# Position bias on one bank: the engine takes the longer side of a tile, GpSimd copies the shorter side backwards from it

## The chip, the cores and the metric

The kernel runs on one core of one Trainium2 chip. The metric is the device time of one execution in microseconds (us), as the median of several runs. The program is one launch, written engine by engine, with semaphores between the engines.

## What is computed

Attention with a learned position bias, and two feed-forward layers behind it. The change touches the bias alone, which depends on the two positions only:

```
scores = q @ k.T / sqrt(64)                     # 4 batches x 8 heads x 576 x 576
rel    = |i - j|
x      = log1p(rel) / log1p(max(i, 1))
h      = relu(x * w1 + b1)                      # 32 hidden values for each (i, j)
scores = scores + (h @ w2)[head, i, j]          # the bias
attn   = softmax(scores) @ v
x = max(attn @ w1, attn @ w2, attn @ w3) @ w_out        # 2304 x 512, 768 wide
x = (sigmoid(x @ w_gate) * (x @ w_val)) @ w_out         # 1536 wide
```

For a row i the bias depends on |i - j| alone: the row is the same function of the distance to the left and to the right of the diagonal, cut at different lengths.

## The kernel before, in words

**Tiles of the bias.** `PositionBias` makes the bias in 36 tiles (index t) of 16 query rows with 8 heads each, 128 partitions in all. A tile has distances up to `ahead - 1` to the right and `back - 1` to the left (`reach`, L122), with `ahead + back = 592`; the longer of the two is `width` (L127). For a tile, VectorE makes three of the four operands of the hidden layer (`maxima`, L217, line L221), ScalarE the fourth (`relu`, L237, line L241), and TensorE multiplies them with the weights into four groups of 32 partitions (`sum`, L256, line L272). The flush then scales each row, adds a constant and writes the tile from PSUM to one of eight buffers `bias_out` in SBUF (`flush`, L160): by ScalarE in L247 (`take_scalar`) or by VectorE in L227 (`take_vector`). SyncE stores it to HBM (`store`, L180, line L185).

**Two ways to lay a tile down.** Tiles below `ONE` = 18 (and all of the first stage) have two banks of PSUM: TensorE writes both sides in their final order, 591 columns. Tiles 18 to 35 have a single bank, `made.one`, the fourth bank of `score_all`. TensorE sums only the `width` distances (0 to w - 1), and the flush writes the row out of them with two instructions: the left side read backwards (d = back - 1 down to 0), and the right side read forwards; the side that is not the longer one leaves the distance 0 out. The sum of tile t waits for the flush of tile t - 1 (L258), as they use the same bank.

**The order of the work.** The order is written out by hand. Tiles 0 to 11 (`PRE` = 12) are made ahead of attention. From then on each attention step s (from -3 on) carries two tiles, 12 + 2(s + 3) and the next, up to tile 35 in step 8 (`bias_steps`, L378). The single-bank tiles 18 to 35 thus lie in the nine steps 0 to 8; in the text these are the first to the ninth step. In such a step the engines do, in program order:
- TensorE (L726): scores of step s + 3 (L683; from step 12 on in another form, L690), sum of the first tile, transposes of the probabilities of step s (L651), sum of the second tile, product with v of step s - 1 (L714).
- ScalarE (L612): output of step s - 2 (L598), two exps of step s + 2 (L578), flush of the first tile, fourth operand of tile t + 2 (L241), flush of the second tile where VectorE doesn't take it, copies of the transposed halves (L585, L588, L590), fourth operand of tile t + 3.
- VectorE (L555): reciprocals of step s + 1 (L531), scores plus bias with the row minimum of step s + 3 (L523), maxima of tile t + 2, copy of the transposed half (L537, L540), flush of the second tile if it is 19, 21, 25, 27, 31 or 33 (`on_vector`, L149), maxima of tile t + 3. Tiles 23, 29 and 35 are flushed by ScalarE.
- GpSimd (L501): norm of step s + 1, which multiplies the probabilities by the reciprocals (L493), once the reciprocals are there; then the epsilon add of step s + 2 (L487). Its later work (`ahead.gpsimd`) starts at attention unit 4, after this stretch.
- SyncE (L449): store of the first tile, then in some steps loads of v, keys and queries, store of the second tile, and loads of bias rows back from HBM (`load_bias`, L324), one of them in every fourth step behind a wait for all stores so far (`wait_stored`, L192, its waits at L29).

A flush waits until the store of the tile eight before it has landed, as it reuses its buffer.

Of the kernel before, what the change touches and what calls it, by code (L numbers as in the profile page):

```python
# [31 lines left out]
class Space:  # L32


    def __init__(self, nc, ctx, prefix):
        self.nc, self.ctx, self.prefix = nc, ctx, prefix

    def ps(self, name, shape):
        return self.ctx.enter_context(self.nc.psum_tensor(self.prefix + name, shape, F32))

    def sem(self, name):
        return self.ctx.enter_context(self.nc.semaphore(self.prefix + name))
# [9 lines left out]
class PositionBias:  # L52
# [14 lines left out]
    def __init__(self, nc, ctx, S, HEADS, HID, hidden, logs, bias_dram, early):  # L67
        space = Space(nc, ctx, "pb_")
        sem = space.sem
        carried = early.carried  # L70
        self.nc, self.S, self.early = nc, S, early
        self.hidden, self.logs = hidden, logs
        self.G = G = P // HID
        self.ROWS = ROWS = G * 4
        self.TILES = TILES = S // ROWS
        self.EDGE = S % P // ROWS
        self.ORDER = (*range(TILES - self.EDGE, TILES), *range(TILES - self.EDGE))
        self.BLK = G * HEADS
        self.BANK = 512
        self.OUTS = carried.OUTS  # L80
        self.rows_of = bias_dram.rearrange("h (s i) m -> s i h m", i=ROWS)
        free = carried.CHUNKS[0]

        def sb(name, shape):
            nonlocal free
            free += (shape[1] + 7) // 8 * 8
            return carried.place("pb_" + name, shape, free - (shape[1] + 7) // 8 * 8)

        self.log = sb("log", [P, S + 5 * TILES])
        self.hid = sb("hid", [P, 2 + self.BLK])  # L90
        self.dist, self.rowl = self.log[:, 0:S], self.log[:, S:S + 4 * TILES]
        self.invr = self.log[:, S + 4 * TILES:S + 5 * TILES]
        self.heads = self.hid[:, 2:2 + self.BLK]
        self.u = sb("u", [P, S])
        self.off = sb("off", [P, 4 * TILES])
        self.noff = sb("noff", [P, 4 * TILES])
        self.head_c = sb("head_c", [P, 1])
        self.first = sb("first", [P, 1])
        self.unit = [[sb(f"unit{e}{v}", [P, S]) for v in range(4)] for e in range(2)]
        self.outb = [carried.outb[:, (S + ROWS) * i:(S + ROWS) * (i + 1)] for i in range(self.OUTS)]  # L100
        with ExitStack() as own:
            ps = Space(nc, own, "pb_").ps
            self.pairs = [ps(f"acc{i}", [P, 2, self.BANK]) for i in range(self.ACCS)]
        self.one = None

        self.log_loaded = sem("log_loaded")
        self.hid_loaded = sem("hid_loaded")
        self.u_done = sem("u_done")
        self.off_done = sem("off_done")
        self.noff_done = sem("noff_done")  # L110
        self.const_ps = sem("const_ps")
        self.cleared = sem("cleared")
        self.table_loaded = sem("table_loaded")
        self.const_ready = sem("const_ready")
        self.max_done = sem("max_done")
        self.relu_done = sem("relu_done")
        self.summed = sem("summed")
        self.act_flushed = sem("act_flushed")
        self.dve_flushed = sem("dve_flushed")
        self.stored = early.bias_stored  # L120

    def reach(self, t):  # L122
# [37 lines left out]
    def flush(self, engine_op, t):  # L160

        ahead, back = self.reach(t)
        w, invr = self.width(t), self.invr[:, self.ORDER[t]:self.ORDER[t] + 1]
        acc, out = self.acc(t), self.outb[t % self.OUTS]
        if t < self.ONE:
            return engine_op(out[:, 0:back + ahead - 1], acc[:, 0:back + ahead - 1], invr, self.head_c[:, 0:1])
        last = None
        for n, step in ((back, -1), (ahead, 1)):

            d0 = 0 if n == w else 1  # L170
            at = 0 if step < 0 else back - 1 + d0
            src = acc[:, n - 1:(d0 - 1 if d0 else None):-1] if step < 0 else acc[:, d0:n]
            last = engine_op(out[:, at:at + n - d0], src, invr, self.head_c[:, 0:1])
        return last

    def sync_start(self, sp):
        sp.dma_start(self.hid[:], self.hidden).then_inc(self.hid_loaded, 16)
# [2 lines left out]
    def store(self, sp, t):  # L180


        ahead, back = self.reach(t)
        self.wait_flushed(sp, t)
        sp.dma_start(self.rows_of[self.ORDER[t]][:, :, self.S - back + 1:self.S + ahead],  # L185
                     self.outb[t % self.OUTS][:, 0:back + ahead - 1]).then_inc(self.stored[t % self.OUTS], 16)
        i, past = divmod(t + 1 - self.EDGE, P // self.ROWS)
        if past == 1:
            self.wait_stored(sp, i * (P // self.ROWS) + self.EDGE)
            self.early.load_bias(sp, 0, i)  # L190
# [149 lines left out]
def attention(nc, given, made, order, B, H, S, D, x_dram, ahead):  # L340
# [10 lines left out]
    NS = len(order)  # L351
    LEAD = 3
# [5 lines left out]
    place, sem = carried.place, Space(nc, carried.space.ctx, "at_").sem  # L358
# [19 lines left out]
    bias_steps = range(-LEAD, (made.TILES - made.PRE) // 2 - LEAD)  # L378
# [3 lines left out]
    def tile(s):  # L382


        return made.PRE + 2 * (s + LEAD)
# [18 lines left out]
    def heads(s):  # L404


        return range(1) if order[s][1] == 0 else range(2)
# [6 lines left out]
    def probs(s, a):  # L414
        u, i = order[s]
        return prob_rem[:, u % 4, REM:REM + S] if i == 0 else prob[:, full_to[s] % FULL, a]

    def column(s, a):
        return 2 * (s % RING) + a
# [20 lines left out]
    def sync(sp):  # L440
# [26 lines left out]
        for u in range(UNITS):  # L467
            if u in next_bias:
                for i in range(TILES):

                    sp.wait_ge(biased, 2 * of_tile(u // B, i))
                    given.load_bias(sp, u // B + 1, i)
            if u and u + given.LOADS - 1 < UNITS:

                sp.wait_ge(summed, of_unit(u - 1, True))
                given.load_qk(sp, u + given.LOADS - 1)
                given.load_v(sp, u + given.LOADS - 1)
            if u:
                store(sp, u - 1)
            ahead.sync(sp, u)  # L480
        store(sp, UNITS - 1)

    def gpsimd(pool):
        def add_eps(s):
            own = slice(column(s, 0), column(s, heads(s)[-1]) + 1)
            pool.wait_ge(exped, rows_to[s + 1])
            nc.gpsimd.tensor_scalar(total_e[:, own], total[:, own], EPS, 1.0, ALU.add, ALU.mult).then_inc(eps_done, 1)  # L487

        def norm(s):
            pool.wait_ge(inverted, s + 1)  # L490
            for a in heads(s):
                pr = probs(s, a)
                nc.gpsimd.tensor_scalar(pr, pr, rinv[:, column(s, a):column(s, a) + 1], 1.0,  # L493
                                        ALU.mult, ALU.mult).then_inc(normed, 1)

        nc.gpsimd.memset(prob_rem[:, :, 0:REM], 0.0).then_inc(padded, 1)
        nc.gpsimd.memset(prob_rem[:, :, REM + S:REM + S + REM], 0.0).then_inc(padded, 1)
        add_eps(0)
        norm(0)
        add_eps(1)  # L500
        for s in range(NS):  # L501
            if s + 1 < NS:
                norm(s + 1)
            if s + 2 < NS:
                add_eps(s + 2)
            ahead.gpsimd(pool, *order[s])

    def vector(dve):
# [132 lines left out]
    def tensor(pe):  # L641
# [98 lines left out]
        product(NS - 1)  # L740

    return Stage(sync, gpsimd, vector, scalar, tensor), AttentionEnd(NS, full_to[NS], biased, taken_lower, taken_upper, taken_r, summed, out_done)


# [624 lines left out]
def layers(nc, TOK, DM, carried, acts, up, ahead, ended, up2_weights, down_w, down2_w, h_dram, t_dram, g_dram, out):  # L1369
# [46 lines left out]
    def sync(sp):  # L1416
# [20 lines left out]
        for i in range(2, up.N):  # L1437
            if i + 2 < up.N:
                up.raw_free(sp, i + 2)
                up.load_raw(sp, i + 2)  # L1440
            if i == 2:
                for c in range(CH):
                    store(up, 0, c, hv)
            if i == up.N - 2:
                sp.wait_ge(up.prod, up.prod_of(up.last_set(up.N - 3), 6))
                for f in range(KF):
                    load_dn(f)
            if i % up.M == up.M - 1 and i > 2:
                for c in range(CH):
                    store(up, i // up.M, c, hv)  # L1450
                    if i == up.N - 1 and c == 0:
                        load_h(0)
# [708 lines left out]
```

## Time and profile before

| | us |
|---|---|
| median of three runs | 999.69 |
| lowest, highest | 998.84, 1001.63 |
| the profiled execution | 999.86 |
| its span (first to last instruction) | 998.1 |

The granted TensorE clock is full throughout (0.998 of 2.4 GHz over the span). The durations below all come from the profiled execution, whose time lies 1.8 us above its span. Engine names are PE (TensorE), ACT (ScalarE), DVE (VectorE), POOL (GpSimd) and SP (SyncE). An idle time in square brackets is that of the engine just before the instruction, with what ended it. Timelines merge successive instructions of one form; where sides of different length are merged, the shape of the first is printed.

### The profile page before, as it was taken

How to read it: one execution, taken by the hardware profiler on the slowest of the kernel's cores; microseconds unless marked ns; L12 is line 12 of the kernel's file. 1: busy time of each engine (PE TensorE's matmuls, PEld its weight loads, DVE VectorE, ACT ScalarE, POOL GpSimd, SP SyncE). 2: the span in 40 equal slices, each digit the busy share in tenths (PEclk: the TensorE clock that was granted, in tenths of full speed). 3: DMA queues.
4: the chain of work that ended last, by engine and by line, in shares of the span. 5: the costliest groups of instructions: out<-in, count | busy, mean ns of one | idle time of the engine just before them, and what ended most of it. 6: DMA issues, size and time to landing. Idle time of an engine off the chain costs nothing.

```text
span 998.1 us, 23432 instructions
## 1 busy us (share of the span) xinstructions
PE 955.8 (96%) x9390; PEld 889.0 (89%) x9390; DVE 720.4 (72%) x1522; ACT 463.3 (46%) x1041; POOL 251.2 (25%) x373
## 2 busy tenths in 40 slices
PE   6889999999999999999999999999999999989998
PEld 2547887787779999999999999999999999979998
DVE  7997678876778875866847657686867667777872
ACT  5898888878774211112235551414233233442440
POOL 0134656555577302110010041332222110000000
PEclk9999999999999999999999999999999999999999
DMA  5875546453131031121343212344535116965441
GB/s 155 309 227 152 190 154 199 130 147 111 49 109 48 22 118 26 42 93 65 107 126 98 72 43 93 88 163 144 178 128 166 71 51 199 342 198 169 123 133 43
DMA packets 105868, 126.79 MB, mean 127 GB/s; under 512 B 8224, under 2 KB 72864, under 8 KB 105760
## 3 DMA queue, kind: packets, MB, share of 16 engines
q1 hardware_dynamic: 105760, 125.29, 40.0%
q8 instruction: 75, 1.23, 0.5%
q14 instruction: 33, 0.27, 0.1%
HBM read 77.41 MB, written 47.86 MB: 126 GB/s over the span
## 4 chain that ended last, share of the span: by engine, by line
PE 83%; DVE 9%; issue 2%; DMA 2%; ACT 1%; POOL 1%; SPq 1%; DVEq 0%; POOLq 0%
PE bank L1969 44%; PE bank L1999 11%; PE at_score L690 8%; PE bank L1989 8%; PE at_out L714 6%; DVE at_prob L523 4%; PE pb_acc L272 2%; PE at_turn_lower L651 2%; PE at_score L272 1%; DMA scratch_g<-u_r 1%; ACT bias_out L247 1%; PE at_score L683 1%; DMA a_sums<-scratch_g 1%; DVE u_r L1582 1%; DVE pb_unit L221 1%
## 5 line engine op out<-in xcount | busy, mean ns | idle before, releaser
L1969 PE MATMUL bank<-t_hi,u_hi 128*128 128x288 f32 x1176 | 347.1, 295 | 5.3 <-DVE u_v L1559 4.3
L1969 PE MATMUL bank<-t_hi,u_lo 128*128 128x288 f32 x1176 | 346.9, 295 | 0.0
L1969 PE MATMUL bank<-t_lo,u_hi 128*128 128x288 f32 x1176 | 346.6, 295 | 0.0
L1969 PEld LDWEIGHTS bank<-t_hi,u_hi 128*128 128x128 f32 x1176 | 220.9, 188 | 8.4 <-DVE u_v L1559 6.3
L1969 PEld LDWEIGHTS bank<-t_lo,u_hi 128*128 128x128 f32 x1176 | 221.0, 188 | 0.0
L1969 PEld LDWEIGHTS bank<-t_hi,u_lo 128*128 128x128 f32 x1176 | 221.0, 188 | 0.0
L1791 ACT COPY u_p<-bank 128x288 f32<-128x288 f32 x84 | 33.1, 394 | 228.4 <-PE bank L1969 228.4
L523 DVE CUSTOM_DVE_ANT_0 at_prob<-at_score,ai_bias 128x576 f32<-128x576 f32 x128 | 91.8, 754 | 44.1 <-PE at_score L690 42.3
L493 POOL TENSOR_SCALAR at_prob<-at_prob,at_rinv 128x576 f32<-128x576 f32 x128 | 93.9, 746 | 89.7 <-DVE at_rinv L531 89.6
L1999 PE MATMUL bank<-b_hi,a_hi 128*128 128x256 f32 x336 | 95.2, 283 | 4.9 <-DVE last_v L1628 3.0
L578 ACT ACTIVATE at_prob<-at_prob,at_low 128x576 f32<-128x576 f32 x128 | 98.4, 774 | 0.0
L714 PE MATMUL at_out<-at_pt,ai_qkv 128*64 128x128 f32 (+1 forms) x1600 | 96.9, 267 | 0.5 <-ACT at_xo L598 0.5
L1999 PE MATMUL bank<-b_lo,a_hi 128*128 128x256 f32 x336 | 95.3, 284 | 0.0
L1999 PE MATMUL bank<-b_hi,a_lo 128*128 128x256 f32 x336 | 95.1, 283 | 0.0
L690 PE MATMUL at_score<-ai_qkv 64*128 64x288 f32 x544 | 84.4, 428 | 7.4 <-DVE at_low L523 5.7
L714 PEld LDWEIGHTS at_out<-at_pt,ai_qkv 128*64 128x64 f32 x1600 | 79.2, 137 | 10.7 <-issue 5.9
L1001 POOL TENSOR_TENSOR u_sums<-u_raw 128x256 f32<-128x256 f32 x21 | 16.3, 776 | 285.9 <-PE bank L1969 149.2
L1582 DVE TENSOR_TENSOR u_r<-u_tmp,u_r 128x288 f32<-128x288 f32 x144 | 71.2, 521 | 3.7 <-DVE u_tmp L1565 0.5
L690 PEld LDWEIGHTS at_score<-ai_qkv 64*128 64x128 f32 x544 | 47.9, 186 | 25.7 <-DVE at_low L523 12.8
L1999 PEld LDWEIGHTS bank<-b_hi,a_hi 128*128 128x128 f32 x336 | 64.1, 191 | 5.3 <-DVE last_v L1628 3.2
L1999 PEld LDWEIGHTS bank<-b_hi,a_lo 128*128 128x128 f32 x336 | 64.3, 191 | 0.0
L1999 PEld LDWEIGHTS bank<-b_lo,a_hi 128*128 128x128 f32 x336 | 64.2, 191 | 0.0
(138 smaller groups left out, 1816.8 us busy)
## 6 DMA issues: line engine op xcount, KB each, us to landing
scratch_g<-u_r SPq DMA_DIRECT2D x24, 576.0 KB, 2.9
scratch_bias<-bias_out SPq DMA_DIRECT2D x36, 295.5 KB, 4.7
ai_qkv<-in_qkv SPq DMA_DIRECT2D x16, 608.0 KB, 5.5
scratch_h<-u_r SPq DMA_DIRECT2D x12, 576.0 KB, 2.9
h_raw<-scratch_h SPq DMA_DIRECT2D x8, 864.0 KB, 4.9
ai_qkv<-in_qkv SPq DMA_DIRECT2D x16, 320.0 KB, 5.6
ai_bias<-scratch_bias SPq DMA_DIRECT2D x16, 288.0 KB, 2.9
u_raw<-in_moe_w SPq DMA_DIRECT2D x36, 128.0 KB, 3.1
```

The lines of the kernel that those rows point to most:

```text
L272: last = self.nc.tensor.matmul(self.acc(t)[self.BLK * v:self.BLK * v + self.BLK, to], self.heads, self.unit[t % 2][v][:, of], start=True, ...
L493: nc.gpsimd.tensor_scalar(pr, pr, rinv[:, column(s, a):column(s, a) + 1], 1.0, ALU.mult, ALU.mult).then_inc(normed, 1)
L523: nc.vector.tensor_tensor_reduce(out=view(probs(s, a)[own]), in0=(score if s < FOUR else halves)[a][own], in1=view(bias[own, n]), scale=-( ...
L578: nc.scalar.activation(probs(s, a), probs(s, a), ACT.Exp, scale=-1.0, bias=low[:, c:c + 1], accum_out=total[:, c:c + 1]).then_inc(exped, 1)
L651: return nc.tensor.transpose(to[:, at:at + REM], src[rows, c:c + P], ident[rows, rows])
L690: last = nc.tensor.matmul(halves[a][:, half], queries[a], k[e][rows[a], HALF * half:HALF * half + HALF], start=True, stop=True)
L714: last = nc.tensor.matmul(outp[D * a:D * a + D, 0:own.stop - own.start], v[e][:, 2 * FULL + a if n == FULL else FULL * a + n], blocks(turn ...
L1582: done = op(to[k], new[k], to[k], alu)
L1791: copy(u.p1[n % 2][:], bank[4 * (n % 2)][:, 0:HALF]).then_inc(u.p1_done, 1)
L1969: last = nc.tensor.matmul(to, w[:, weight, kt], t[c][:, act, kt], start=(k < 4 and kt == 0 and s == 0), stop=(kt == 1 and s == 2), skip_gr ...
L1989: last = nc.tensor.matmul(bank[t % 8][:, 0:HALF], w[f][:, d * P:d * P + P], h[q % 2][:, f], start=(f == 0 and s == 0), stop=(f == KF - 1 a ...
L1999: done = nc.tensor.matmul(to, x[:, a, p], y[b][:, p], start=(start and p == 0 and s == 0), stop=(stop and p == PAIRS - 1 and s == 2), skip ...
```

## The change

In the single-bank tiles the engine that flushes writes the longer side alone, the left one (backwards) where it is `width` long, else the right one, both with the distance 0 on the diagonal. GpSimd then fills the other side from `bias_out` itself, with one `tensor_copy` that reads the longer side backwards from the neighbour of the diagonal (`mirror`). It waits for the flush (`wait_flushed`) and increments a new semaphore `mirrored`. SyncE's store of such a tile waits for `mirrored` in place of the flush (`wait_whole`); TensorE's next sum still waits for the flush alone. On GpSimd both copies of a step stand behind the norm and the epsilon add of that step; its loop now starts at step -3, and the order of the other instructions stays.

```diff
--- before.py
+++ after.py
@@ -117,6 +117,7 @@
         self.summed = sem("summed")
         self.act_flushed = sem("act_flushed")
         self.dve_flushed = sem("dve_flushed")
+        self.mirrored = sem("mirrored")
         self.stored = early.bias_stored
 
     def reach(self, t):
@@ -164,14 +165,27 @@
         acc, out = self.acc(t), self.outb[t % self.OUTS]
         if t < self.ONE:
             return engine_op(out[:, 0:back + ahead - 1], acc[:, 0:back + ahead - 1], invr, self.head_c[:, 0:1])
-        last = None
-        for n, step in ((back, -1), (ahead, 1)):
-
-            d0 = 0 if n == w else 1
-            at = 0 if step < 0 else back - 1 + d0
-            src = acc[:, n - 1:(d0 - 1 if d0 else None):-1] if step < 0 else acc[:, d0:n]
-            last = engine_op(out[:, at:at + n - d0], src, invr, self.head_c[:, 0:1])
-        return last
+        if back == w:
+            return engine_op(out[:, 0:back], acc[:, back - 1::-1], invr, self.head_c[:, 0:1])
+        return engine_op(out[:, back - 1:back - 1 + ahead], acc[:, 0:ahead], invr, self.head_c[:, 0:1])
+
+    def mirror(self, pool, t):
+
+
+        ahead, back = self.reach(t)
+        out = self.outb[t % self.OUTS]
+        self.wait_flushed(pool, t)
+        if back >= ahead:
+            to, src = out[:, back:back + ahead - 1], out[:, back - 2:(back - 1 - ahead if back > ahead else None):-1]
+        else:
+            to, src = out[:, 0:back - 1], out[:, 2 * back - 2:back - 1:-1]
+        self.nc.gpsimd.tensor_copy(to, src).then_inc(self.mirrored, 1)
+
+    def wait_whole(self, sp, t):
+        if t < self.ONE:
+            self.wait_flushed(sp, t)
+        else:
+            sp.wait_ge(self.mirrored, t - self.ONE + 1)
 
     def sync_start(self, sp):
         sp.dma_start(self.hid[:], self.hidden).then_inc(self.hid_loaded, 16)
@@ -181,7 +195,7 @@
 
 
         ahead, back = self.reach(t)
-        self.wait_flushed(sp, t)
+        self.wait_whole(sp, t)
         sp.dma_start(self.rows_of[self.ORDER[t]][:, :, self.S - back + 1:self.S + ahead],
                      self.outb[t % self.OUTS][:, 0:back + ahead - 1]).then_inc(self.stored[t % self.OUTS], 16)
         i, past = divmod(t + 1 - self.EDGE, P // self.ROWS)
@@ -495,14 +509,17 @@
 
         nc.gpsimd.memset(prob_rem[:, :, 0:REM], 0.0).then_inc(padded, 1)
         nc.gpsimd.memset(prob_rem[:, :, REM + S:REM + S + REM], 0.0).then_inc(padded, 1)
-        add_eps(0)
-        norm(0)
-        add_eps(1)
-        for s in range(NS):
-            if s + 1 < NS:
+        for s in range(-LEAD, NS):
+            if -1 <= s < NS - 1:
                 norm(s + 1)
-            if s + 2 < NS:
+            if 0 <= s + 2 < NS:
                 add_eps(s + 2)
+            if s in bias_steps:
+                for t in (tile(s), tile(s) + 1):
+                    if t >= made.ONE:
+                        made.mirror(pool, t)
+            if s < 0:
+                continue
             ahead.gpsimd(pool, *order[s])
 
     def vector(dve):
```

## Rows read from the trace of the kernel before

**Rows 1.** The page, busy time of each engine: us (share of the span) xinstructions.

```profile
PE 955.8 (96%) x9390; PEld 889.0 (89%) x9390; DVE 720.4 (72%) x1522; ACT 463.3 (46%) x1041; POOL 251.2 (25%) x373
```

**Rows 2.** Windows: stretch, length; busy us (xcount) per engine; clock; DMA share; GB/s.

```profile
57.80:62.70 4.90, 4.40 (x68) 2.53 (x66) 4.90 (x14) 4.58 (x12) 1.66 (x3) 1.00 1.01 314
...
95.00:105.00 10.00, 10.00 (x160) 8.50 (x158) 7.43 (x21) 8.35 (x25) 5.61 (x11) 1.00 0.20 61
```

**Rows 3.** Waits, 36 to 86 us (then SP's own): us in total, times, longest.

```profile
PE at_score L272 <- ACT bias_out L247: 6.7, 9, 1.4
...
SPq L29 <- DMA scratch_bias<-bias_out: 8.0, 3, 3.5
```

**Rows 4.** Timeline of all engines, 36 to 52 us: start, us, engine, line.

```profile
42.11 1.07 DVE L227 TENSOR_SCALAR bias_out<-at_score,pb_log,pb_head_c 128x255 f32<-128x255 f32 x2
...
44.04 1.09 ACT L247 ACTIVATE bias_out<-at_score,pb_head_c,pb_log 128x271 f32<-128x271 f32 x2 [1.47 <-PE at_score L272]
...
45.18 0.72 PE L272 MATMUL at_score<-pb_unit,pb_hid 128*32 128x304 f32 x8 [0.75 <-ACT bias_out L247]
```

**Rows 5.** Timeline of ACT and of PE, 52 to 86 us.

```profile
53.97 1.09 ACT L247 ACTIVATE bias_out<-at_score,pb_head_c,pb_log 128x336 f32<-128x336 f32 x2
...
55.12 0.80 PE L272 MATMUL at_score<-pb_unit,pb_hid 128*32 128x352 f32 x8 [1.44 <-ACT bias_out L247]
...
70.73 0.96 PE L272 MATMUL at_score<-pb_unit,pb_hid 128*32 128x448 f32 x8 [0.98 <-ACT bias_out L247]
...
82.04 1.06 PE L272 MATMUL at_score<-pb_unit,pb_hid 128*32 128x512 f32 x8 [0.50 <-ACT bias_out L247]
...
84.41 1.24 PE L690 MATMUL at_score<-ai_qkv 64*128 64x288 f32 x8
```

**Rows 6.** Groups by shape, 38 to 84.5 us: busy us, mean ns, idle before.

```profile
L247 ACT ACTIVATE bias_out<-at_score,pb_head_c,pb_log 128x496 f32<-128x496 f32 x1 | 0.8, 766 | 0.5 <-PE at_score L272 0.5
...
L247 ACT ACTIVATE bias_out<-at_score,pb_head_c,pb_log 128x352 f32<-128x352 f32 x1 | 0.6, 635 | 0.0
...
L227 DVE TENSOR_SCALAR bias_out<-at_score,pb_log,pb_head_c 128x336 f32<-128x336 f32 x1 | 0.6, 617 | 0.0
...
L247 ACT ACTIVATE bias_out<-at_score,pb_head_c,pb_log 128x304 f32<-128x304 f32 x1 | 0.6, 605 | 0.2 <-PE at_score L272 0.2
```

**Rows 7.** POOL: groups by shape, then its timeline; last, the chain of waits.

```profile
L493 POOL TENSOR_SCALAR at_prob<-at_prob,at_rinv 128x576 f32<-128x576 f32 x128 | 93.9, 746 | 89.7 <-DVE at_rinv L531 89.6
...
L487 POOL TENSOR_SCALAR at_total_e<-at_total 128x2 f32<-128x2 f32 x64 | 12.7, 198 | 13.2 <-ACT at_prob L578 8.9
...
L880 POOL TENSOR_TENSOR t_sums<-t_sums,x_raw 128x288 f32<-128x288 f32 x8 | 9.0, 1130 | 0.6
...
69.79 0.45 POOL L487 TENSOR_SCALAR at_total_e<-at_total 128x2 f32<-128x2 f32 x1 [0.70 <-ACT at_prob L578]
...
82.44 1.46 POOL L493 TENSOR_SCALAR at_prob<-at_prob,at_rinv 128x576 f32<-128x576 f32 x2 [0.75 <-DVE at_rinv L531]
...
88.62 0.05 PE at_turn_lower L651
```

**Rows 8.** DVE: maxima by shape, then the timeline of its fifth step's ends.

```profile
L221 DVE TENSOR_SCALAR pb_unit<-pb_u,pb_noff 128x432 f32<-128x432 f32 x3 | 1.2, 464 | 0.0
...
L221 DVE TENSOR_SCALAR pb_unit<-pb_u,pb_noff 128x448 f32<-128x448 f32 x3 | 1.2, 439 | 0.0
...
57.97 0.15 DVE L531 RECIPROCAL at_rinv<-at_total_e 128x2 f32<-128x2 f32 x1
...
63.12 0.15 DVE L531 RECIPROCAL at_rinv<-at_total_e 128x2 f32<-128x2 f32 x1
```

**Rows 9.** Timeline of SP; landing times of bias loads; the page's list of transfers.

```profile
50.04 0.33 SPq L332 DMA_DIRECT2D ai_bias<-scratch_bias  x1
...
DMA to landing us min/median/max: 2.8/3.2/5.5
...
scratch_bias<-bias_out SPq DMA_DIRECT2D x36, 295.5 KB, 4.7
```

## The prediction

> **What bounds the kernel now.** The page comes first: the span is 998.1 us and TensorE (PE) is busy for 96% of it [rows 1], so only a stretch in which PE waits can give time back. The windows come next. The steady attention steps from 95 to 105 us have PE busy for all of 10.00 us, while the fifth of the nine steps in which tiles 18 to 35 of the bias are made beside attention has it busy for 4.40 of 4.90, with VectorE (DVE) at 4.90 of 4.90 [rows 2]. So the nine steps, from 38.4 to 84.4 us, are the place, and what happens at 84.4 goes on to the end at PE's pace. The table of waits of that stretch names the wait: before L272, the sums of a tile, PE stood idle for 6.7 us in nine times until ScalarE (ACT) had flushed the one bank [rows 3]. The timeline shows its form. ACT's two flush instructions of tile 20 run from 44.04 for 1.09 us, and the sum of tile 21 starts at 45.18, after 0.75 us of idle; one step earlier DVE's pair for tile 19 takes 1.07 us and releases the sum of tile 20 [rows 4]. PE's transposes fill a part of the flush: where they are the long ones, 0.50 us of a pair of 1.08 us stay open [rows 5], so they cover about 0.58. In two steps ACT, not the one flush, is behind: 1.44 us before the sum of tile 25 and 0.98 us before that of tile 31 [rows 5].
>
> **The change, part by part.** *Flush.* Each of the 18 flushes of tiles 18 to 35 becomes one instruction over the longer side instead of two. The pair costs 1.07 to 1.10 us whatever the tile, as its two sides always add up to 591 columns. One alone is 605 ns at 304 columns and 766 ns at 496 on ACT, that is 0.84 ns a column on 350 ns; DVE's is 617 ns at 336 [rows 6]. What counts is which flushes lie on PE's way:
> - The first flush of a step, always on ACT, lies between the two sums of the step. It counts for tiles 20, 22, 26, 28, 32 and 34. For tile 18 it does not: DVE is the late one in that step, and the next scores wait for it.
> - DVE's flush of tile 19, which releases tile 20, counts [rows 4].
> - In the two steps where ACT is late, the flush before counts too, since it stands in the same queue: tiles 23 and 24, and 29 and 30 [rows 5].
> - The other second flushes run beside the product and the scores, about 2 us of PE's work, and count nothing; if that cover went, each would give 0.3 to 0.5 us more.
>
> That makes eleven. The pairs are 10 x 1.08 + 1.07 = 11.9 us. The singles on ACT have 320, 304, 320, 336, 368, 400, 416, 432, 464 and 496 columns, 3856 together: 10 x 0.350 + 3856 x 0.00084 = 6.7 us, and DVE's 0.62 makes 7.4. The difference is **4.5 us**. Is something else late instead? Every single from tile 26 on takes 0.66 us or more, over the 0.58 that the transposes need, so PE still waits for the flush and gets all of the saving.
>
> *Scores after the phase.* They wait for the flush of tile 35, but start when the product ends: at most 0.1 us, taken as nothing.
>
> *The copies.* GpSimd (POOL) gets 18 copies of 79 to 287 columns, read backwards in SBUF. No row has such a copy. From below, a scalar instruction of 2 columns takes 198 ns and one of 576 takes 746, so 0.96 ns a column and 0.27 to 0.47 us a copy; from above, the costliest instruction with 288 columns, one with two inputs, takes 1.13 us [rows 7]. I take the lower, as a copy has one input too. In its busiest step POOL would then do 1.47 + 0.19 + 0.9 = 2.6 us of some 4.6, and by the upper end 3.9: it stays free in both.
>
> *What stands behind a copy on POOL.* In a step the order is: the norms of the next step, the epsilon add, both copies. The second waits for the flush of the step's second tile, and the norms of the step after stand behind it. They wait for a reciprocal that DVE makes only at the start of its next step, so the copy is mostly over. The worst place is the last step: the norms now starting at 82.44 must wait for the flush of tile 35, which ends at about 84.3, and for its copy; they are then over at about 86.1. Their transposes start at 88.62 [rows 7]: 2.5 us of slack by the clock of before, and nothing is paid. With a copy of 1.13 us, 1.7 are left.
>
> *What stands behind it on SP.* Stores now wait for the copy. In SP's queue behind them are loads of bias, of keys, queries and values. A flush that is 0.3 to 0.5 us shorter with a copy of 0.3 to 0.5 behind it puts the store where it was. SP stood for 8.0 us in three waits for stores to land [rows 3]; what hangs on them is a load of bias. The one asked for at 50.04, of which such loads took at most 5.5 us to land, is there by about 57 [rows 9], and DVE first reads it after the reciprocal at 63.12 [rows 8]: 6 us of slack, and 3 when the reader comes some 3 us sooner. Price: nothing, also if each store came 1 us later. Flushes reuse a buffer eight tiles on, four steps or some 19 us, against the 4.7 us of a store [rows 9].
>
> *Port.* DVE's maxima and POOL do meet: an epsilon add that started at 69.79, inside a maximum, took 0.45 us instead of 0.20 [rows 7]. DVE pays too: three maxima of 432 columns average 464 ns, against 439 for 448 columns [rows 8]. I put this into the range and the first rival, not into the sum. Such a meeting agrees with a rule of the Trainium skill (SBUF — State Buffer, Who interferes with whom): the pair of SBUF ports is locked by whichever starts first, a two-port DVE instruction or a GpSimd one, and the other blocks fully. By it one copy holds DVE for up to its whole length, which is the full price in that rival.
>
> The sum: 999.9 (the profiled execution; its span is 998.1) - 4.5 = 995.4. The median of the runs is 999.7, 0.2 lower, which gives 995.2; I say 995.3.
>
> **The rivals.** *First: DVE becomes the bound in the middle.* For it: in the fifth step DVE had no idle time, from one reciprocal at 57.97 to the next at 63.12 [rows 8], 5.15 us; without the second instruction of its flush (0.39 us) it needs 4.76, and PE's step shrinks to 4.4. If two copies of 0.4 us each block it in every step, it pays up to 0.8 us a step. Against it: there is about half a microsecond between DVE's flush and the sum that needs it, and the last steps and the first ones have more room. So 0.3 to 0.4 us in five or six steps, about 2 us of the 4.5 lost: 997.3.
>
> *Second: the copy is what costs (slower).* Its place is POOL's order. From the norms at 39.2 to the transposes at 88.6, POOL has 49.4 us for ten pairs of norms (14.7), the adds (1.8) and 18 copies. So it decides from (49.4 - 16.5) / 18 = 1.83 us a copy; from 1.6 on, the gain shrinks. At 2.5 us a copy the transposes come 18 x 0.67 = 12 us late: 1012. For it speaks only that no row shows a backwards read on POOL; against it, that even two inputs cost 1.13 us at the widest copy [rows 7], and that ACT reads a side backwards at nearly no surcharge: the line through its 304 and 496 backwards columns gives 646 ns at 352, and 352 forwards took 635 [rows 6].
>
> *Third: given back later (no change).* The nine steps get shorter but transfers set the pace: the DMA engines' share is 1.01 in the fifth step [rows 2], and SP's queue is late. Then about 999.7. Against it: no wait of a computing engine in the stretch ends with a DMA, and the margin of the bias load is 6 us.
>
> **How the numbers follow.** Forecast 0.63, first rival 0.17, third 0.14, second 0.06. A measurement of this kernel tells 0.3%, 3 us, from no change. The forecast's gain of 4.5 is beyond that; of the first rival, whose gain is 1.5 to 3.5, I count 0.07 as faster and 0.10 as the same. Faster 0.70, same 0.24, slower 0.06. The range takes in the forecast with the small terms left out (0.1 for the scores, half a microsecond of scatter on either side, 994.0) and the first rival to its poor end with scatter, 999.0; the third and the second stay mostly outside.
>
> **What would show it.** In the profile after: one flush instruction a tile, 0.6 to 0.8 us; PE's idle time before L272 for ACT at about 2 us instead of 6.7; the first scores of L690, now at 84.41 [rows 5], at about 79.9; copies of 0.27 to 0.47 us; norms of the tenth step over before their transposes; the time from there to the end unchanged at 914 us. Wrong would be: waits of the sums for DVE's maxima or flush (first rival), transposes waiting for POOL (second), an unchanged end with new DMA waits (third).

## The result, and the profile after

| | before | after |
|---|---|---|
| median, us | 999.90 (6 runs) | 994.48 (6 runs) |
| lowest to highest | 998.54 to 1001.63 | 993.13 to 995.73 |
| span of the profiled execution | 998.1 | 992.4 |

The ratio is 0.9949, with a 95% interval of 0.9937 to 0.9960: the kernel is 4.0 to 6.3 us faster. A second measurement of the same kernel gave 0.9952 (0.9938 to 0.9967).

The page of the kernel after, its span and busy times:

```profile
span 992.4 us, 23432 instructions
...
PE 954.9 (96%) x9390; PEld 888.7 (90%) x9390; DVE 719.2 (72%) x1516; ACT 458.3 (46%) x1029; POOL 259.0 (26%) x391
```

PE does the same work in less time [rows 1]. The timeline of PE, nine steps; L286 is the L272 of before, L707 the L690:

```profile
38.06 0.80 PE L286 MATMUL at_score<-pb_unit,pb_hid 128*32 128x352 f32 x8
...
42.43 0.75 PE L286 MATMUL at_score<-pb_unit,pb_hid 128*32 128x320 f32 x8 [0.72 <-DVE bias_out L241]
...
43.91 0.72 PE L286 MATMUL at_score<-pb_unit,pb_hid 128*32 128x304 f32 x8 [0.28 <-ACT bias_out L261]
...
52.61 0.80 PE L286 MATMUL at_score<-pb_unit,pb_hid 128*32 128x352 f32 x8 [0.52 <-ACT bias_out L261]
...
60.24 0.88 PE L286 MATMUL at_score<-pb_unit,pb_hid 128*32 128x400 f32 x8 [0.43 <-DVE bias_out L241]
...
77.78 1.07 PE L286 MATMUL at_score<-pb_unit,pb_hid 128*32 128x512 f32 x8 [0.17 <-ACT bias_out L261]
...
80.01 1.24 PE L707 MATMUL at_score<-ai_qkv 64*128 64x288 f32 x8
```

From the first sum of tile 18 to the first scores of L707 are 41.95 us. Before, tile 18's sum started here:

```profile
38.42 0.80 PE L272 MATMUL at_score<-pb_unit,pb_hid 128*32 128x352 f32 x8
```

The same distance was 84.41 - 38.42 = 45.99 [rows 5]. This distance is called **the stretch** below. It has shrunk by 4.04 us. The wait of tile 21's sum (128x304, at 43.91) is 0.28 us instead of 0.75 [rows 4], that of tile 25's (52.61) 0.52 instead of 1.44, and that of tile 35's (77.78) 0.17 instead of 0.50 [rows 5]. New is the wait at 60.24: the sum of tile 28 comes 0.43 us late for a flush of DVE.

The waits from 36 to 82 us, in total, times, longest:

```profile
POOL bias_out L182 <- DVE bias_out L241: 9.7, 6, 2.2
POOL at_prob L507 <- DVE at_rinv L548: 6.5, 6, 1.7
...
PE at_score L286 <- ACT bias_out L261: 1.9, 7, 0.5
...
PE at_score L286 <- DVE bias_out L241: 1.1, 2, 0.7
```

PE's waits for ACT before L286 are 1.9 us instead of 6.7 [rows 3], those for DVE 1.1. GpSimd now waits for flushes, 9.7 us for those of DVE, and its norms (L507) still wait for DVE's reciprocals, 6.5 us in six times: they come when DVE lets them, not when the copies do.

The groups by shape from 38 to 80 us, busy us, mean ns, idle before:

```profile
L235 DVE TENSOR_SCALAR pb_unit<-pb_u,pb_noff 128x432 f32<-128x432 f32 x3 | 1.3, 493 | 0.0
...
L235 DVE TENSOR_SCALAR pb_unit<-pb_u,pb_noff 128x448 f32<-128x448 f32 x3 | 1.2, 441 | 0.0
...
L182 POOL COPY bias_out<-bias_out 128x287 f32<-128x287 f32 x2 | 0.9, 470 | 1.8 <-DVE bias_out L241 1.7
...
L261 ACT ACTIVATE bias_out<-at_score,pb_head_c,pb_log 128x496 f32<-128x496 f32 x1 | 0.8, 763 | 0.5 <-PE at_score L286 0.5
...
L261 ACT ACTIVATE bias_out<-at_score,pb_head_c,pb_log 128x304 f32<-128x304 f32 x1 | 0.6, 603 | 0.4 <-PE at_score L286 0.4
...
L182 POOL COPY bias_out<-bias_out 128x111 f32<-128x111 f32 x1 | 0.5, 473 | 1.6 <-DVE bias_out L241 1.6
...
L182 POOL COPY bias_out<-bias_out 128x95 f32<-128x95 f32 x1 | 0.3, 262 | 0.1
L182 POOL COPY bias_out<-bias_out 128x79 f32<-128x79 f32 x1 | 0.3, 252 | 1.5 <-ACT bias_out L261 1.5
```

A flush of 304 columns takes 603 ns and one of 496 takes 763, as before [rows 6], and there is one a tile. The last two copies, of 95 and 79 columns, run where DVE makes no maxima and take 262 and 252 ns; the one of 111 columns meets a maximum and takes 473. DVE's maxima of 432 columns take 493 ns (464 before [rows 8]); those of 448, which meet no copy, 441 (439 before).

GpSimd's timeline, for tile 18, in the fifth step and at the end of the stretch:

```profile
39.89 0.38 POOL L182 COPY bias_out<-bias_out 128x239 f32<-128x239 f32 x1
...
58.34 0.44 POOL L182 COPY bias_out<-bias_out 128x223 f32<-128x223 f32 x1
60.25 0.50 POOL L182 COPY bias_out<-bias_out 128x207 f32<-128x207 f32 x1 [1.47 <-DVE bias_out L241]
61.49 1.47 POOL L507 TENSOR_SCALAR at_prob<-at_prob,at_rinv 128x576 f32<-128x576 f32 x2 [0.74 <-DVE at_rinv L548]
...
79.75 0.25 POOL L182 COPY bias_out<-bias_out 128x79 f32<-128x79 f32 x1 [1.53 <-ACT bias_out L261]
79.97 1.47 POOL L507 TENSOR_SCALAR at_prob<-at_prob,at_rinv 128x576 f32<-128x576 f32 x2
```

The copy of tile 18, 239 columns, is over at 40.27, before DVE's next maxima start at 40.34: it meets none and takes 0.38 us. So the time of a copy rises with its columns also where it meets no maximum, and it is the 0.47 us of 111 columns against these 0.38 of 239 that shows a meeting.

The tenth step's norms start at 79.97, right behind the copy of tile 35, and are over at 81.4. Their transposes start at 84.06.

### The profile page after: what moved, and what is told of

It is laid out like the page before. It is cut to its first block, busy times and chain, and to the rows that moved or that the text cites. A ratio compares the mean times of both kernels' runs of the same rounds, so it can differ in the third digit from the quotient of the medians.

```text
span 992.4 us, 23432 instructions
## 1 busy us (share of the span) xinstructions
PE 954.9 (96%) x9390; PEld 888.7 (90%) x9390; DVE 719.2 (72%) x1516; ACT 458.3 (46%) x1029; POOL 259.0 (26%) x391
## 4 chain that ended last, share of the span: by engine, by line
PE 82%; DVE 10%; issue 2%; DMA 2%; POOL 1%; SPq 1%; ACT 1%; DVEq 0%; POOLq 0%
PE bank L1986 44%; PE bank L2016 11%; PE at_score L707 8%; PE bank L2006 8%; PE at_out L731 6%; DVE at_prob L540 4%; PE pb_acc L286 2%; PE at_turn_lower L668 2%; DVE pb_unit L235 2%; DMA scratch_g<-u_r 1%; PE at_score L286 1%; DMA a_sums<-scratch_g 1%; DVE u_r L1599 1%; DVE t_sum_lo L1225 1%; PE at_score L700 0%
## 5 line engine op out<-in xcount | busy, mean ns | idle before, releaser
L540 DVE CUSTOM_DVE_ANT_0 at_prob<-at_score,ai_bias 128x576 f32<-128x576 f32 x128 | 91.7, 753 | 41.6 <-PE at_score L707 41.5
L507 POOL TENSOR_SCALAR at_prob<-at_prob,at_rinv 128x576 f32<-128x576 f32 x128 | 93.9, 746 | 75.1 <-DVE at_rinv L548 75.1
L707 PE MATMUL at_score<-ai_qkv 64*128 64x288 f32 x544 | 84.4, 428 | 7.1 <-DVE at_low L540 5.5
L707 PEld LDWEIGHTS at_score<-ai_qkv 64*128 64x128 f32 x544 | 47.9, 186 | 25.3 <-DVE at_low L540 12.5
```

Of the source, the lines that this page charges most:

```text
L540: nc.vector.tensor_tensor_reduce(out=view(probs(s, a)[own]), in0=(score if s < FOUR else halves)[a][own], in1=view(bias[own, n]), scale=-( ...
L707: last = nc.tensor.matmul(halves[a][:, half], queries[a], k[e][rows[a], HALF * half:HALF * half + HALF], start=True, stop=True)
```

## The experiments

All stretches below are read as above, from the profile of each run.

**The kernel after, once more (e1_again).** No edit.

> The changed kernel once more, unaltered, to see how far its parts scatter. In its first profile the stretch from the first sum of tile 18 (38.06) to the first scores of L707 (80.01) took 41.95 us against 45.99 before, and the rest to the end of the span 912.4 against 913.7. My theory (only the nine steps got shorter): the stretch takes 41.9 +- 0.2 again and the rest 913.0 +- 1, so the 1.3 us outside the stretch are scatter. Rival (something behind the stretch got shorter too): the rest stays at 912.4 +- 0.3 while the kernel before keeps 913.7.

Measured: 995.01 us against 999.55, ratio 0.9952. The stretch took 41.98 us (80.78 - 38.80), the rest to the end of the span 912.5. So the stretch repeats within 0.03 us, and it is the fine instrument here: the interval of the ratio reaches more than 1 us to either side. The rest did not come back to 913.0, but lies inside "+- 1"; what it says is settled by the last experiment.

**Without the copies (e2_no_copy).** The shorter side of the tiles 18 to 35 is left out of the computation.

```diff
-        self.wait_whole(sp, t)
+        self.wait_flushed(sp, t)
...
-                    if t >= made.ONE:
-                        made.mirror(pool, t)
+                    pass
```

> Leaves out GpSimd's copies: the store waits for the flush alone, and the shorter side of tiles 18 to 35 goes out as the buffer has it. It gives what the copies and their waits cost. My theory (the copies are hidden but for the port): the 0.43 us that the sum of tile 28 waits for VectorE go, since VectorE's maxima get back to 0.37 to 0.45 us each, and the stretch takes 41.4 to 41.6 us instead of 41.95. First rival of the prediction (copies hold VectorE up on the way): 40.5 or less. If VectorE is late there by its own work: 41.9, the wait stays.

Measured: 993.33 us, ratio 0.9934 (0.9920 to 0.9947); the stretch took 41.30 us (79.89 - 38.59), a little under the forecast of 41.4 to 41.6. The wait of 0.43 us of tile 28's sum is gone. Counted from the start of the sum before, tile 28's sum comes 0.50 us sooner than in the kernel after and tile 22's 0.16, as in the kernel before. So the copies cost 0.65 us on PE's way, and the shorter flushes alone bring 45.99 - 41.30 = 4.69 us. The busy time of DVE's 48 maxima (L235) of tiles 20 to 35, in the kernel after and then without the copies:

```profile
40.20:76.20 36.00, 19.25 (x48) 1.00 0.89 288
```

```profile
40.70:76.70 36.00, 17.63 (x48) 1.00 0.88 286
```

The columns are the stretch's length, busy time, count, clock, DMA share and GB/s. That is 19.25 - 17.63 = 1.6 us of DVE time, of which 0.65 end up on PE's way.

**The pair of flush instructions, and the copy behind it (e3_pair_and_copy).** `flush` as before, the rest as after.

```diff
-        if back == w:
-            return engine_op(out[:, 0:back], acc[:, back - 1::-1], invr, self.head_c[:, 0:1])
-        return engine_op(out[:, back - 1:back - 1 + ahead], acc[:, 0:ahead], invr, self.head_c[:, 0:1])
+        last = None
+        for n, step in ((back, -1), (ahead, 1)):
...
+        return last
```

> The flush of before, two instructions, with GpSimd's copy and the new waits behind it. It gives the cost of the other half of the change alone. My theory: nothing on TensorE's way but what the port costs VectorE, so the stretch takes 46.0 to 46.8 us (before 45.99) and the time is that of before within 0.1%. Rival (copies are expensive on the way, and the shorter flush hid it): over 47.5 us.

Measured: 1000.64 us, ratio 1.0009 (0.9999 to 1.0019), the stretch 46.19 us (84.28 - 38.09). With PE waiting for ACT anyway, the copies and the new waits of the stores cost 0.2 us. SP waited for the copies 16.4 us in all in this run, and among the engines' waits of the stretch none ended with a DMA.

**Only the eleven counted tiles (e4_eleven).** Only the tiles named in `mirrors` take one flush and a copy.

```diff
+    def mirrors(self, t):
+        return t in (19, 20, 22, 23, 24, 26, 28, 29, 30, 32, 34)
...
-                    if t >= made.ONE:
+                    if made.mirrors(t):
```

> Only the eleven tiles that the prediction counted (19, 20, 22, 23, 24, 26, 28, 29, 30, 32, 34) take one flush and a copy; the other seven keep the two instructions and no copy. My theory: nearly the whole gain stays, the stretch takes 42.0 to 42.5 us (tile 27's flush on VectorE is 0.4 us longer again, which the sum of tile 28 waits for). Rival (every flush counts about the same): 7 of 18 parts are lost, 45.99 - 11/18 x 4.04 = 43.5 us.

Measured: 997.16 us, ratio 0.9972 (0.9962 to 0.9983), the stretch 43.21 us (81.68 - 38.47). This is a miss: 1.26 us of the gain are lost where I expected up to 0.55, and the number is nearer to the rival's 43.5. The timeline of PE in this run shows where; the edit is 12 lines long, so the sums are L298:

```profile
47.63 0.72 PE L298 MATMUL at_score<-pb_unit,pb_hid 128*32 128x304 f32 x8 [0.58 <-DVE bias_out L253]
...
56.56 0.83 PE L298 MATMUL at_score<-pb_unit,pb_hid 128*32 128x368 f32 x8 [0.25 <-DVE bias_out L253]
...
61.77 0.88 PE L298 MATMUL at_score<-pb_unit,pb_hid 128*32 128x400 f32 x8 [0.74 <-DVE bias_out L253]
```

The sums of tiles 22, 26 and 28 wait for the flushes of 21, 25 and 27, DVE's pairs: 0.58, 0.25 and 0.74 us. Counted from the start of the sum before, the three come 0.49, 0.32 and 0.31 us later than in the kernel after. That is 1.12 of the 1.26 us. The other 0.14 lie between the sum of tile 35, whose flush is a pair again, and the first scores: 2.37 us instead of 2.23.

**Only the other seven (e5_seven).** `mirrors` returns `t in (18, 21, 25, 27, 31, 33, 35)`.

> Only the seven tiles that the prediction did not count (18, 21, 25, 27, 31, 33, 35) take one flush and a copy. My theory: no gain, the stretch takes 45.7 to 46.3 us against 45.99 before. Rival (every flush counts about the same): 45.99 - 7/18 x 4.04 = 44.4 us.

Measured: 998.84 us, ratio 0.9996 (0.9987 to 1.0005), the stretch 45.88 us (84.98 - 39.10). Alone these seven bring 0.11 us. The timeline of PE shows tile 18 in the first step:

```profile
43.92 0.75 PE L298 MATMUL at_score<-pb_unit,pb_hid 128*32 128x320 f32 x8 [1.18 <-DVE bias_out L253]
...
45.87 0.72 PE L298 MATMUL at_score<-pb_unit,pb_hid 128*32 128x304 f32 x8 [0.75 <-ACT bias_out L273]
```

The flush of tile 18 is shorter, so tile 19's sum comes early, and then the sum of tile 20 waits 1.18 us for DVE instead of 0.76. What the one saves the other waits. The 0.11 us lie at the end, where the scores come 2.24 us after the sum of tile 35 instead of 2.37. So neither theory as worded holds for both runs: seven alone give 0.11, eleven alone 2.78, all eighteen 4.04. The missing 1.15 us appear only when both are there.

**Copies read forwards (e6_forward).** The shorter side is then a shifted copy and not the mirrored one.

```diff
-            to, src = out[:, back:back + ahead - 1], out[:, back - 2:(back - 1 - ahead if back > ahead else None):-1]
+            to, src = out[:, back:back + ahead - 1], out[:, back - ahead:back - 1]
...
-            to, src = out[:, 0:back - 1], out[:, 2 * back - 2:back - 1:-1]
+            to, src = out[:, 0:back - 1], out[:, back:2 * back - 1]
```

> GpSimd reads the longer side forwards instead of backwards, so the shorter side is not mirrored; all else is the same. If reading backwards costs GpSimd nothing, the copies take the same 0.25 to 0.52 us, 0.26 at 95 columns and 0.25 at 79 in the last step. If it costs, they get shorter by more than 0.03 us.

Measured, GpSimd's groups by shape:

```profile
L182 POOL COPY bias_out<-bias_out 128x287 f32<-128x287 f32 x2 | 0.9, 470 | 1.8 <-DVE bias_out L241 1.7
...
L182 POOL COPY bias_out<-bias_out 128x111 f32<-128x111 f32 x1 | 0.5, 469 | 1.6 <-DVE bias_out L241 1.6
...
L182 POOL COPY bias_out<-bias_out 128x95 f32<-128x95 f32 x1 | 0.3, 263 | 0.1
L182 POOL COPY bias_out<-bias_out 128x79 f32<-128x79 f32 x1 | 0.3, 253 | 1.5 <-ACT bias_out L261 1.5
```

The means stand at 470, 469, 263 and 253 ns against 470, 473, 262 and 252 of the backwards copies. Reading backwards costs GpSimd nothing. The stretch was 41.94 us, the time of the one run 993.12.

**Each copy four times (e7_copy_x4), and eight times (e8_copy_x8).**

```diff
-        self.nc.gpsimd.tensor_copy(to, src).then_inc(self.mirrored, 1)
+        for n in range(4):
+            if n:
+                pool.wait_ge(self.mirrored, 4 * (t - self.ONE) + n)
+            self.nc.gpsimd.tensor_copy(to, src).then_inc(self.mirrored, 1)
```

> Each copy is made four times in a row, each waiting for the one before. That makes a tile's copies about 1.9 us in all, near the 1.83 us from which the second rival of the prediction has GpSimd decide. My theory: the stretch grows by what the port costs VectorE and by some waits for norms late in it, 42.5 to 45 us. If GpSimd has more room than worked out: 42.0. If less, because a copy can't start before its flush: over 46.

> Each copy is made eight times, about 3.8 us a tile. By the prediction's sum GpSimd's order then decides: 18 x (3.8 - 1.83) = 35 us over the kernel before, some 1035 us. If the copies stayed off TensorE's way: 995.

Measured with four: 1000.10 us, ratio 1.0005 (0.9996 to 1.0014), the stretch 46.31 us (84.77 - 38.46), more than my 45. All of the gain is gone. From the timeline of all engines in the fourth step:

```profile
51.11 4.01 POOL L185 COPY bias_out<-bias_out 128x287 f32<-128x287 f32 x8
...
54.75 2.19 DVE L238 TENSOR_SCALAR pb_unit<-pb_u,pb_noff 128x368 f32<-128x368 f32 x3
55.09 1.65 POOL L510 TENSOR_SCALAR at_prob<-at_prob,at_rinv 128x576 f32<-128x576 f32 x2
...
57.26 0.63 DVE L244 TENSOR_SCALAR bias_out<-at_score,pb_log,pb_head_c 128x352 f32<-128x352 f32 x1
...
57.94 0.83 PE L289 MATMUL at_score<-pb_unit,pb_hid 128*32 128x368 f32 x8 [1.36 <-DVE bias_out L244]
```

Three maxima of 368 columns take 2.19 us here, beside copies and norms, where the timeline of the kernel after has 1.27 for the same three. DVE's flush of tile 25 is then late, and the sum at 57.94 waits 1.36 us for it. Over the stretch PE waited 5.3 us for DVE and never for GpSimd.

But GpSimd is full as well. The norms start at 55.09 right behind eight copies, not after a wait for the reciprocals, and its timeline has no idle time from 43.3 to 88.1 us. Its copies take 1.72 us a tile with the gaps between them, close to the 1.83 us of the second rival, whose sum would leave 18 x (1.83 - 1.72) = 2 us of the gain. None is left. The late norms fall on DVE's maxima, so the full queue and the port act together, and this run does not separate them. The port alone shows in the first step, ahead of all that: the sum of tile 20 waits 1.21 us for DVE, in the kernel after 0.72.

With eight: 1027.43 us, ratio 1.0276 (1.0262 to 1.0291), the stretch 65.44 us (103.77 - 38.33). The waits from 38 to 104 us:

```profile
DVE at_rinv L551 <- POOL at_total_e L504: 20.8, 6, 4.1
...
PE at_turn_lower L671 <- POOL at_prob L510: 13.1, 5, 3.3
```

```profile
114.78 0.37 PE L671 MATMUL at_turn_lower<-ai_ident,at_prob 64*128 64x64 f32 x1 [3.57 <-POOL at_prob L510]
```

Now it is GpSimd's order: its epsilon adds and norms are late, and DVE and the transposes wait for them. GpSimd has no idle time from 40.2 to 114.8 us. The last line is the start of the tenth step's transposes, 26.3 us later than in the kernel before, where the timeline of PE has them at 88.46. The time is 27.6 us over that of before, not 35, because the copies were shorter than the 3.8 us a tile that I took: all eighteen tiles together give 3.35 us a tile with the gaps, for which the sum of the prediction gives 18 x (3.35 - 1.83) = 27.4 us. PE's granted clock was 0.84 on average from 50 to 104 us; what that adds is not separated.

**Fourteen tiles (e9_fourteen).** `mirrors` returns the eleven and 21, 25 and 27.

> The eleven tiles of the experiment before, and 21, 25 and 27, whose flushes are VectorE's; only 18, 31, 33 and 35 keep the two instructions. With eleven the stretch took 43.21 us, and the sums of tiles 22, 26 and 28 waited 0.58, 0.25 and 0.74 us for exactly these three flushes. New theory (once the nine steps are shorter, VectorE's second flushes are late, so they count as well): the stretch falls to 41.9 to 42.2 us. Rival (the 1.2 us come from another place, such as the mixed order of copies on GpSimd): it stays over 42.8.

Measured: 995.00 us, ratio 0.9946 (0.9930 to 0.9961), the stretch 42.10 us (80.12 - 38.02). Three tiles, which brought next to nothing without the eleven, bring 43.21 - 42.10 = 1.11 us with them. That settles the interplay. Tiles 18, 31, 33 and 35 together are worth 0.15 us, of which 0.13 lie at the end, between the sum of tile 35 and the scores.

**ScalarE flushes 19 and 27 (e10_act_19_27).**

```diff
-        return t % 3 == 1 if t < self.PRE else t % 6 in (1, 3) and t >= self.PRE + 4
+        return t % 3 == 1 if t < self.PRE else t in (21, 25, 31, 33)
```

> The changed kernel with the flushes of tiles 19 and 27 on ScalarE instead of VectorE. In the profile after, the sums of tiles 20 and 28 wait 0.72 and 0.43 us for VectorE, while ScalarE stands idle for 1.46 and 0.88 us ahead of the flushes of tiles 20 and 28. Theory (VectorE is the late engine at these two places): the stretch falls from 41.95 to 40.9 to 41.3 us, 0.1% of the time. Rival (ScalarE becomes the late one instead): 41.9 or more.

Measured: 993.44 us, ratio to the kernel before 0.9939 (0.9923 to 0.9955), the stretch 41.33 us (79.79 - 38.46), 0.62 shorter than after, a little less than expected. The timeline of PE at the two places:

```profile
42.03 0.75 PE L286 MATMUL at_score<-pb_unit,pb_hid 128*32 128x320 f32 x8
...
59.47 0.88 PE L286 MATMUL at_score<-pb_unit,pb_hid 128*32 128x400 f32 x8
...
61.70 0.91 PE L286 MATMUL at_score<-pb_unit,pb_hid 128*32 128x416 f32 x8 [0.65 <-ACT bias_out L261]
```

The sums of tiles 20 and 28 (42.03 and 59.47) no longer wait. A part comes back at 61.70, where the sum of tile 29 waits 0.65 us for ACT, which is now the late one in that step. It has the shortest stretch and the lowest time of the kernels that compute all, but its time and that of the kernel after lie inside each other's intervals; only the stretch tells them apart.

**The kernel before, once more (e11_before_again).** No edit.

> The kernel before, profiled a second time, for the part behind the stretch. If the 1.3 us that the first pair of profiles differ by behind the first scores of L707 (913.7 against 912.4) are scatter, this one shows 911 to 913.5 there and again 46.0 in the stretch. If the change did shorten it, it shows 913.5 or more.

Measured: 1000.44 us, one run; behind the stretch 998.7 - 85.89 = 912.8 us. In ten other profiles of this study, of every kernel but the one of eight copies, this part took 911.2 to 912.8 us, and 913.7 in the first profile of before. The two profiles of before differ by 0.9 us there, and the ten others spread over 1.6, though what they compute behind the stretch is the same: scatter covers the 1.3 us. The gain that a profile can tell is the 4.04 us of the stretch. The stretch itself was 47.55 here, not the 46.0 I wrote, and the windows say why:

```profile
43.00:46.00 3.00, 2.09 (x26) 0.70 (x26) 3.00 (x12) 1.83 (x4) 0.94 (x2) 0.89 0.94 308
46.00:47.00 1.00, 1.00 (x20) 0.90 (x18) 1.00 (x3) 0.56 (x1) 0.00 (x0) 0.50 1.01 221
```

```profile
43.00:46.00 3.00, 2.02 (x31) 0.88 (x32) 3.00 (x12) 1.87 (x5) 0.94 (x2) 1.00 1.01 354
```

The second fence is the first profile of before, in which the granted clock stayed at 1.00 here. In the new one it fell to 0.50, the lower of the two levels (1.2 GHz), late in the window from 43 to 46 us, and it was at 1.00 again in the window from 49.3 us on. PE was busy for 2.09 of 3.00 us in the window in which it fell and for 2.02 in the one in which it did not, so these rows don't tell why. The loss lies between the sums of tiles 21 and 22, 4.20 us instead of 2.66; ahead of that the stretch has 6.78 us in this profile and 6.76 in the first, behind it 36.57 in both. So the stretch of before stays 45.99.

## Why the prediction was right or wrong

**What bounds the kernel** held: the nine steps were the place, ACT's flush the wait. The third rival is refuted: the part behind the stretch took 913.7 and 912.8 us in the two profiles of before and 912.4 and 912.5 in those of after, so it gave nothing back.

**The sum**, 4.5 us, came out as 4.04 in the stretch and 4.5 to 5.4 in the medians. Whether the 0.5 to 1.4 us between the two are scatter alone is left open; the interval of the first ratio, 4.0 to 6.3 us, holds both. The starts of PE's sums show how the 4.04 us are made up, in us:

| from one sum to the next | before | after | no copies | eleven | seven | fourteen |
|---|---|---|---|---|---|---|
| behind the eleven counted flushes | 22.52 | 17.99 | 17.96 | 17.97 | 22.55 | 17.97 |
| tile 21 to 22 | 2.66 | 2.82 | 2.66 | 3.31 | 2.66 | 2.83 |
| tile 25 to 26 | 2.74 | 2.73 | 2.74 | 3.05 | 2.74 | 2.74 |
| tile 27 to 28 | 2.79 | 3.29 | 2.79 | 3.60 | 2.79 | 3.31 |
| tile 35 to the first scores | 2.37 | 2.23 | 2.24 | 2.37 | 2.24 | 2.36 |
| the four others | 12.91 | 12.89 | 12.91 | 12.91 | 12.90 | 12.89 |

The first row takes in tile 18 to 20, 20 to 21, 22 to 23, 24 to 25, 26 to 27, 28 to 29, 30 to 31, 32 to 33 and 34 to 35. It shrinks by 22.52 - 17.99 = 4.53 us, which is the prediction's 4.5: that part was right in place and size. Three other steps were not.
- *"The other second flushes run beside the product and the scores ... and count nothing."* That was true of the kernel before (seven alone: 0.11 us), and false of the shortened one: there 21, 25 and 27 are worth 1.11 us. In the timeline of before, the sums of 22, 26 and 28 had no wait. The cover that I named was there only while ACT's flushes made each step longer. The sentence "if that cover went, each would give 0.3 to 0.5 us more" had the right size, 0.31 to 0.49; I did not see that the change itself takes the cover away. With the eleven alone the first row shrinks in full, and 1.77 us come back at the three sums, so that 2.78 are left. That the miss did not spoil the number is luck: the change shortens all eighteen flushes, also those that I had counted as nothing.
- *"I put this into the range and the first rival, not into the sum"* of the port: the copies cost 0.65 us of the stretch, at the sums of tiles 22 and 28, and 1.6 us of DVE's time (e2_no_copy). The first rival had the right engine and the right step, the fifth, where DVE had no idle time [rows 8], but it expected the loss in five or six steps and it came in two, 2 us against 0.65. DVE is nonetheless close to being the bound: it is busy for 40.08 of the 41.95 us.
- *"Scores after the phase ... at most 0.1 us, taken as nothing"*: the single flush of tile 35 gave 0.14.

**The copies' duration**, 0.27 to 0.47 us, came out as 0.25 to 0.52. What I left out is what a meeting with DVE's maxima adds, not the reading backwards, which costs nothing (e6_forward).

**The second rival** was unlikely for the reason given, and its sum holds: at 3.35 us a tile it gives 27.4 us of loss and 27.6 were measured (e8_copy_x8). What it lacks is the port. At 1.72 us a tile the gain is gone already, where the sum leaves 2 us, and PE's waits end with DVE (e7_copy_x4). The tenth step's transposes start at 88.46 in the timeline of before, not at 88.62, so the slack was 2.4 us and not 2.5, which changes nothing.

**The port.** Copies that meet a maximum take 0.41 to 0.52 us, those that meet none 0.25 and 0.26 at 79 and 95 columns and 0.38 at 239, and DVE's maxima lose 1.6 us in all. That both sides pay, each in some meetings, is what the Trainium skill's rule has (SBUF — State Buffer, Who interferes with whom): the pair of ports is locked by whichever starts first, for the whole instruction. The trace agrees in kind; it shows that both get longer, not what holds them.

**Stores** waited for copies, 16.4 us in total in e3_pair_and_copy, and no engine waited for what stood behind them, as predicted.

## What to carry to other kernels

A wait that the trace does not show can be just behind the one that it does. After summing what is taken off the path, lay the steps out again with the new lengths and ask every "hidden" term once more: here three flushes that had no wait became worth 1.1 us. Work that is moved to GpSimd can fit into its queue and still cost: here GpSimd is busy for 20.65 of the 41.95 us, and the copies cost 0.65 us through VectorE, so price them against VectorE's slack. And where a change touches less than 5% of a program, measure the distance between two fixed instructions of the profile: it repeated within 0.03 us in two profiles of the kernel after, while runs of the whole spread over 2.6. Look at the granted clock first, as its fall made the same distance 1.56 us longer in one profile.

## What was not expected of the hardware

The granted clock fell for some 3 us in the midst of the work, to 0.50 in the windows from 46 us on, in one of two profiles of the same program (e11_before_again), and the stretch was 1.56 us longer. And GpSimd's copy read backwards in SBUF runs at exactly the pace of a forward one, 470 ns for 287 columns with the meetings at the port in it, 252 or 253 for 79 without.
